# A recurrent attention block with two feed-forward layers: scaling in front of the scores, first loads and gate rows moved, the third group's keys transposed before the first weight splits of the second layer

### What is the reference?

```python
for t in range(S):
    m_new = np.maximum(f_gate[:, :, t] + m, i_gate[:, :, t])
    f_stab = np.exp(f_gate[:, :, t] + m - m_new)
    i_stab = np.exp(i_gate[:, :, t] - m_new)
    m = m_new
    C = f_stab[:, :, None, None] * C + i_stab[:, :, None, None] * np.einsum('bhd,bhe->bhde', vt, kt)
    n = f_stab[:, :, None] * n + i_stab[:, :, None] * kt
    h_tilde = np.einsum('bhde,bhe->bhd', C, qt)
    nq = np.einsum('bhd,bhd->bh', n, qt)[:, :, None]
    denom = np.maximum(np.abs(nq), 1.0)
    y[:, :, t] = 1.0 / (1.0 + np.exp(-o_gate[:, :, t])) * h_tilde / denom
# x: y as [1536, 320]
rms = np.sqrt(np.mean(x * x, axis=-1, keepdims=True) + 1e-06)
xn = x / rms * rms_g
g = xn @ w_gate                                   # 320 -> 1536
x2 = (g / (1.0 + np.exp(-g)) * (xn @ w_val)) @ w_out   # 1536 -> 320
h = x2 @ w_in                                     # 320 -> 2048
y = (np.maximum(h, 0.0) + alpha * np.minimum(h, 0.0)) @ w_out2
```

### Which lines change?

Five things change. In the merged order the scaling of a group's normalised rows (`scale` of group g-1) stands in front of the scores (`S` of group g) instead of behind them; the opening keeps its old order. The first tile has marks of its own (`FIRST_MARKS`), which put the gate rows of the next tile one item or a few later. The first `w_in` loads wait for 17 instead of 18 pieces and no longer for the low part of w_out. The queries and keys of the third group of tile 1 are loaded before the first `w_out2` load instead of behind it. In every tile but the last, VectorE transposes the third group's keys behind the last hidden block of the first layer and in front of the two weight splits that stand there (the first two of the second layer), instead of early in the second layer.

```diff
--- before.py
+++ after.py
@@ -60,8 +60,8 @@
 ATT = [("rows", n) for n in range(N_ROWS)] + [("gates", 0)]
 for _g in range(G):
 
-    ATT += [("qT", _g), ("kT", _g)] + [("norm", _g - 1)] * (_g > 0) + [("D0", _g), ("D1", _g), ("S", _g)]
-    ATT += [("scale", _g - 1)] * (_g > 0) + [("state", _g), ("inter", _g), ("intra", _g)] + [("norm", _g)] * (_g == G - 1)
+    ATT += [("qT", _g), ("kT", _g)] + [("norm", _g - 1)] * (_g > 0) + [("D0", _g), ("D1", _g)]
+    ATT += [("scale", _g - 1)] * (_g > 0) + [("S", _g), ("state", _g), ("inter", _g), ("intra", _g)] + [("norm", _g)] * (_g == G - 1)
 ATT += [("scale", G - 1)] + [("xT", g) for g in range(G)]
 MLP = [("gate", 0), ("val", 0)]
 for _j in range(1, J1):
@@ -75,13 +75,16 @@
 MARKS = [(0, 0), (2, 0), (10, 6), (14, 7), (34, 22), (35, 23), (37, 24), (38, 25), (57, 37), (58, 37), (68, 38), (69, 40), (71, 40)]
 
 
-def merged():
+FIRST_MARKS = [(0, 0), (6, 0), (11, 6), (15, 6), (16, 7)] + MARKS[4:]
+
+
+def merged(marks):
 
 
     out, k = [], 0
     for n, item in enumerate(MLP):
         out.append(("mlp", item))
-        (n0, k0), (n1, k1) = [pair for pair in zip(MARKS, MARKS[1:]) if pair[0][0] <= n + 1][-1]
+        (n0, k0), (n1, k1) = [pair for pair in zip(marks, marks[1:]) if pair[0][0] <= n + 1][-1]
         due = k0 + (k1 - k0) * (n + 1 - n0) // (n1 - n0)
         while k < due:
             out.append(("att", ATT[k]))
@@ -102,6 +105,9 @@
 PIECE_BEHIND = [("inter", 0), ("scale", 0), ("inter", 1), ("scale", 1), ("inter", 2)]
 
 OPENING = [a for a in ATT if a[0] != "xT"] + [("xT", G - 1)]
+for _g in range(1, G):
+    OPENING.remove(("scale", _g - 1))
+    OPENING.insert(OPENING.index(("S", _g)) + 1, ("scale", _g - 1))
 for _g in range(G - 1):
     OPENING.insert(OPENING.index(("intra", _g + 1)) + 1, ("xT", _g))
 
@@ -113,14 +119,14 @@
 KEEP_GATE = 5
 LATE_BEHIND = [1] + list(range(2, 2 * (len(PIECES) - EARLY) + 1, 2))
 
-MERGED = merged()
+MERGED = merged(MARKS)
 EPILOGUE = [("mlp", m) for m in MLP]
 PROLOGUE = []
 for _a in OPENING:
     PROLOGUE.append(("att", _a))
     PROLOGUE += [("weights", (k,)) for k, at in enumerate(PIECE_BEHIND) if at == _a]
 FIRST = []
-for _item in MERGED:
+for _item in merged(FIRST_MARKS):
     FIRST.append(_item)
     if _item[0] == "mlp":
         FIRST += [("weights", (EARLY + k,)) for k, at in enumerate(LATE_BEHIND) if MLP.index(_item[1]) == at]
@@ -522,14 +528,14 @@
             load_qk(1, 1)
             spread_m(1, 1)
 
-            sp.wait_ge(s_w_hi, len(PIECES))
+            sp.wait_ge(s_w_hi, len(PIECES) - 1)
             sp.wait_ge(s_wgv_lo, 2 * NPC)
             sp.wait_ge(s_wv_lo, NPC)
-            sp.wait_ge(s_wo_lo, NPC)
             for p in range(2):
                 load_win(p, p)
+            load_qk(1, 2)
+            sp.wait_ge(s_wo_lo, NPC)
             load_w2(0, 0, 0)
-            load_qk(1, 2)
             spread_m(1, 2)
             stream(0)
             store(0)
@@ -767,6 +773,12 @@
                 return vec.transpose(dst[:, :, :].rearrange("p c (t b) -> p c b t", b=4),
                                      src.rearrange("p (c b f) -> p c b f", c=PAIRS, b=4)[:, :, :, 0:QS])
 
+            def keys(n):
+
+                dve.wait_ge(s_load_kd, 64 * (n - G + 1))
+                dve.wait_ge(s_S_mm, BACK + 2 * n)
+                blocks(kT, kd).then_inc(s_kT, 1)
+
             def att(what, g, t):
                 n = G * t + g
                 if what == "rows":
@@ -777,10 +789,8 @@
                     dve.wait_ge(s_load_qd[n % 2], 64 * ((n - G) // 2 + 1))
                     dve.wait_ge(s_inter_mm, BACK + n)
                     blocks(qT, qd(n)).then_inc(s_qT, 1)
-                elif what == "kT" and not opening(t):
-                    dve.wait_ge(s_load_kd, 64 * (n - G + 1))
-                    dve.wait_ge(s_S_mm, BACK + 2 * n)
-                    blocks(kT, kd).then_inc(s_kT, 1)
+                elif what == "kT" and g < G - 1 and not opening(t):
+                    keys(n)
                 elif what == "S":
                     for half in range(2):
                         dve.wait_ge(s_S_mm, BACK + 2 * n + half + 1)
@@ -848,6 +858,8 @@
                     dve.wait_ge(s_hid_lo, BACK + n - 1)
                     vec.scalar_tensor_tensor(hid[:, p], u[:, :], 0.5, GV[1][:, 0:TW], ALU.mult, ALU.mult).then_inc(s_hid, 1)
                     if j == J1 - 1:
+                        if t < NT - 1:
+                            keys(G * (t + 1) + G - 1)
                         split_win(t, 0)
                         split_win(t, 1)
                 elif what == "x2":
```

### Where does the old version spend its time?

The page is one execution under the profiler, slowest core; times in us unless marked ns, Lnnn a source line. Parts: engine busy times, 40 slices in busy tenths (PEclk is TensorE's granted clock), DMA queues, the critical chain, the costliest instruction groups (busy, mean ns, idle before and its releaser), DMA issues.

```text
span 487.9 us, 8981 instructions
## 1 busy us (share of the span) xinstructions
PE 468.7 (96%) x3053; PEld 451.2 (92%) x3053; DVE 327.2 (67%) x640; ACT 215.1 (44%) x546; POOL 238.0 (49%) x255
## 2 busy tenths in 40 slices
PE   7998899989999999998999999998999999999996
PEld 5887899979999999998999999998999999988996
DVE  7585984958887554669888564578889532237563
ACT  2352455353645424155745424245655422245652
POOL 6431556726657225335657324245666422235673
PEclk9999999997999999999999999999999999999999
DMA  7867446172444593222454394214443310004563
GB/s 115 176 127 164 132 118 202 40 193 47 116 114 117 107 145 93 68 66 74 110 119 115 102 155 114 68 26 103 120 117 91 96 37 0 1 12 120 135 125 100
DMA packets 83129, 49.82 MB, mean 102 GB/s; under 512 B 43508, under 2 KB 81932, under 8 KB 83084
## 3 DMA queue, kind: packets, MB, share of 16 engines
q1 hardware_dynamic: 82940, 49.08, 42.4%
q10 hardware_dynamic: 144, 0.16, 0.1%
HBM read 47.23 MB, written 2.00 MB: 101 GB/s over the span
## 4 chain that ended last, share of the span: by engine, by line
PE 71%; DVE 14%; issue 6%; POOL 3%; ACT 3%; DMA 2%; SPq 0%; DVEq 0%; ACTq 0%; POOLq 0%
PE bank L1127 36%; PE bank L1140 15%; PE bank L1143 7%; PE bank L1086 4%; DVE u L866 2%; PE bank L1074 2%; DMA shared<-in_moe_w_out 2%; PE bank L1022 2%; DVE xr L820 2%; DVE xn L827 1%; DVE win L836 1%; PE bank L1081 1%; PE bank L1097 1%; POOL w L975 1%; PE bank L1179 1%
## 5 line engine op out<-in xcount | busy, mean ns | idle before, releaser
L983 POOL TENSOR_TENSOR hidT<-hid,hidT 128x384 fp32r<-128x384 f32 x112 | 117.7, 1051 | 196.8 <-ACT hidT L606 196.7
L606 ACT CAST hidT<-hid 128x384 fp32r<-128x384 f32 x112 | 57.4, 513 | 118.7 <-DVE hid L849 77.4
L1127 PE MATMUL bank<-x2T,win 128*128 128x384 f32 x512 | 102.1, 344 | 1.9 <-DVE win L836 1.1
L1127 PEld LDWEIGHTS bank<-x2T,win 128*128 128x128 f32 x512 | 90.0, 193 | 3.4 <-DVE win L836 2.1
L843 DVE SCALAR_TENSOR_TENSOR u<-th,bank 128x384 f32<-128x384 f32 x48 | 26.5, 552 | 75.9 <-ACT th L631 75.9
L1127 PE MATMUL bank<-xT,wg 128*128 128x384 f32 x384 | 75.3, 338 | 2.0 <-DVE u L843 2.0
L1127 PE MATMUL bank<-xT,wv 128*128 128x384 f32 x384 | 75.5, 339 | 0.6 <-DVE hid L849 0.6
L1127 PEld LDWEIGHTS bank<-xT,wg 128*128 128x128 f32 x384 | 65.6, 188 | 3.8 <-DVE u L843 2.3
L1127 PEld LDWEIGHTS bank<-xT,wv 128*128 128x128 f32 x384 | 66.7, 188 | 1.6 <-DVE hid L849 0.9
L1140 PE MATMUL bank<-w,hidT 128*128 128x320 f32 x360 | 63.6, 312 | 1.3 <-POOL w L975 1.2
L975 POOL TENSOR_TENSOR w<-shared,w 128x320 fp32r<-128x320 f32 x60 | 53.3, 888 | 14.2 <-ACT w L625 14.2
(11 more groups left out here) (138 smaller groups left out, 630.0 us busy)
## 6 DMA issues: line engine op xcount, KB each, us to landing
shared<-in_moe_w_out SPq DMA_DIRECT2D x38, 320.0 KB, 5.4
shared<-in_moe_w_in SPq DMA_DIRECT2D x34, 256.0 KB
dx<-m_rows SPq DMA_DIRECT2D x9, 512.0 KB, 4.1
shared<-in_moe_w_in SPq DMA_DIRECT2D x34, 128.0 KB
k_in<-in_k SPq DMA_DIRECT2D x12, 160.0 KB, 4.3
v_in<-in_v SPq DMA_DIRECT2D x12, 160.0 KB, 4.6
o_in<-in_o_gate SPq DMA_DIRECT2D x12, 160.0 KB, 4.4
shared<-in_moe_w_gate SPq DMA_DIRECT2D x6, 256.0 KB
```

What stands on the lines that cost most here:

```text
L606: a.copy(hidT[:, i % NH, 0], hid[:, i % 2]).then_inc(s_hid_hi, 1)
L983: gp.tensor_tensor(hidT[:, i % NH, 1], hid[:, i % 2], hidT[:, i % NH, 0].bitcast(F32), ALU.subtract).then_inc(s_hid_lo, 1)
L1127: last = te.matmul(dst, w[:, blk, col:col + P], x[:, part, xb, :], start=(n == 0), stop=(n == len(terms) - 1))
```

### How long did it take before?

| | |
|---|---|
| median of 3 runs | 489.53 us (487.44 to 491.53) |
| the profiled execution | 489.75 us, span 487.9 us |
| PE busy | 468.7 us (96%) |
| DVE busy | 327.2 us (67%) |
| POOL busy | 238.0 us (49%) |
| ACT busy | 215.1 us (44%) |
| DMA | 49.82 MB, mean 102 GB/s |

### Did it help?

Run time went up by 1.2%.

The changed kernel takes 495.88 us (495.63 to 496.42, four executions) beside 490.27 us for the kernel before: a ratio of 1.0124, 95% interval 1.0077 to 1.0171. It is slower by 1.2%; 483.8 us was forecast. The profiled execution took 495.73 us with a span of 493.9 us.

What follows compares the result with a forecast made beforehand. TensorE was taken to bound the kernel, busy 110.36 of 111.90 us in a middle tile. From 489.5 us, 4.5 for the first tile's change of layer and 1.2 for scaling and keys were subtracted: 483.8 us, range 480.5 to 488.5.

Steps and rivals of the forecast that it cites:

- The early loads: First tile's change of layer: 2.1 us of TensorE idle and probably the slow clock go, about 4.5 of 5.4 us.
- The times named for the w_out2 load: First tile's change of layer: load keeps its place, about 96, and is expected by 101 to 103.
- The scaling and the keys: Three tiles: key transposition fills VectorE's 1.19 us wait, scaling leaves before x2; 0.4 us each, about 1.2 us.
- The danger named as the strongest: Keys not landed, weight splits wait, idle and slow clock return, up to 1.5 us more per tile: 494 us; over-1%-slower chance 0.08.
- the later gate rows: Start of the first tile: they relieve VectorE; nothing counted for it.

### Why was the prediction wrong?

The time was forecast at 483.8 us, a gain of 5.7, and came out at 495.88 against 490.27 us. The main cause is a term that the forecast didn't have: with the scaling put in front, the scores of a group fall one place back among the attention's items, the second group's behind one whole product of the feed-forward layers and the third group's behind two. The new order alone made the kernel before 8.5 us slower (499.07 against 490.59 us, the same session), and putting only the scores back to their place in the changed kernel took it from 495.88 to 488.78 us.

How a place in a list costs 2.4 to 2.8 us per tile, step by step in the second tile, which begins 0.7 us later than before: the scores times decays are done 4 us later; the transfer that overwrites the decay buffer waits for them and is issued at 221.17 instead of 217.05; GpSimd waits for it and masks the next group's decays from 225.06 to 227.95 instead of from 221.23 to 224.24; VectorE's operation on the denominators, 128 x 8 elements, takes 1.26 us instead of 0.17 beside it; VectorE's next weight split, third in the second layer, is late; TensorE waits 1.99 us for it instead of 0.38, and once its clock falls to 1.2 GHz for 3.4 us. This is shown from both sides: the kernel before with nothing but the masking held back to that place took 495.37 us, with 1.24 us for the same operation, 1.60 instead of 0.49 us for another in front of it and a 2.45 us wait; and the changed kernel with the masking left out took 490.64 us with 0.16 and 0.90 us. Some 0.7 us per tile remain without the masking. They go with the late scores of the third group: in their old place TensorE had them to work on until GpSimd's part of a w_out2 block was ready, and without them it stands 0.88 us for it. No run isolates this wait.

The same collision also takes most of the gain of the first tile. There the stretch from the last value product of the first layer to the third product of the second took 16.76 us before, 16.10 us in the changed kernel (with a 1.28 us operation and a 2.23 us wait), 14.15 us with the whole order put back and 14.4 us with only the scores put back.

Point by point:

- The early loads were judged right in size. Forecast: the wait for the first w_out2 load, 2.1 us of TensorE idle and most of 3.4 us of slow clock go, 4.5 us in all. With the loads moved alone the kernel took 486.03 instead of 490.59 us, and the first tile 115.4 instead of 120.1 us. The times named for the w_out2 load were too early: it was issued at 99.4, not about 96, and ScalarE had it at 104.8, not by 101 to 103; 0.44 us of TensorE's 2.1 us stayed.
- The scaling and the keys were to give 0.4 us in each of three tiles. This is the step that failed. It said that the products of scores and decays come to the place that the scaling leaves, priced that as an exchange on VectorE, and stopped there; what waits for those products, the transfer into the buffer of the decays that they read and the masking behind it, was not followed. In its place stood 2.8 and 2.4 us more in the two middle tiles, and about 2 us at the first tile's change of layer. The early scaling with the scores kept in place measured 490.37 against 490.87 us, nothing that can be told from zero. The keys gave nothing either: their 1.1 us do fit into VectorE's idle time in front of the splits, but the middle tiles with the keys alone took 111.98 and 111.95 us against 111.90, so VectorE's crowded stretch, which they left, was not what set the pace of those tiles.
- The danger named as the strongest, keys that have not landed, was real but not in the changed kernel. With the keys alone, VectorE waited 7.03 us and the kernel took 498.44 us; with keys and early loads, 2.27 us and 493.66 us; with the gate rows later as well, none and 489.42 us. The 494 us named there came close to the measured time by another way.
- For the later gate rows nothing was counted. In front of late loads they cost and return about the same (488.95 us alone, slightly faster than before). Beside early loads they only cost: 488.73 against 486.03 us. They are one reason, beside the late scores, why the first tile kept nothing of what the loads gained there.

The timed medians in the order in which the parts can be stacked, before 490.3 to 490.9 us: loads 486.0, and gate rows 488.7, and keys 489.4, and order 495.9 us. The last step is 6.5 us, more than the whole loss of 5.6 us, and the first is the only one that gains.

### What carries over to other kernels?

Where several engines walk one merged list, moving an item forward moves its neighbours back by one slot; price the neighbours by what waits for them over two or three hops, buffers and transfers included, and not only by the engine that runs them. A transposition, split or copy put in front of work that TensorE needs must have its transfer landed by then in every tile, and the first tile is the one where it has not. Take such a change apart before it is kept: here one part of it alone gave 486.0 us, and the four together 495.9.

### What did the runs show of the hardware?

- A VectorE operation can be held up by GpSimd for many times its own length. The masking is two GpSimd instructions of 1.3 to 1.6 us. The TENSOR_SCALAR on 128 x 8 elements took 0.17 us when GpSimd was idle and, in thirteen of the fourteen profiles (the other leaves the masking out), 1.24 to 1.29 us when it began during one of the two; each time it ended 0.02 to 0.04 us behind that one, at 227.97 and 227.95 in the changed kernel, at 230.44 and 230.41 with the masking held back. The kernel before has this too, one group earlier, where TensorE doesn't wait for it (1.26 us, at 204.94). The Trainium skill, page "SBUF — State Buffer", section "Who interferes with whom", says that VectorE in its two-port modes, which that kind of operation can enter, and GpSimd take a shared pair of ports for a whole instruction and the other one blocks; by that rule the trace agrees, with the numbers above.
- Combined operations with two SBUF inputs (SCALAR_TENSOR_TENSOR) are held up in the same way. The first one on the denominators, 128 x 8, took 0.17 us alone, 0.44 and 1.09 us in the middle tiles of the changed kernel, each time ending 0.03 us behind a masking instruction. The one that makes xr, 128 x 320, took 0.48 to 0.49 us alone and 1.60 us with the masking held back, where it began within the first masking instruction. In the changed kernel's second tile it began together with the second masking instruction, at 226.31; there it kept its 0.48 us, and that masking instruction took 1.63 us where the first took 1.29. The RECIPROCAL behind them kept its 0.20 us, within the masking too: at 206.97 in the changed kernel.
- The clock can fall after the same idle time or not. At the end of the opening TensorE stands 2.0 us for the last group's rows in the timelines read. The clock then went to 1.2 GHz for 3.4 us at 42 to 44 us in four of fourteen profiles (the changed kernel, the early scaling with and without the loads, the masking held back), though the opening is the same in all. In the changed kernel it fell after a wait of 1.99 us in the second tile, and not after 2.23 us in the first and 2.61 us in the third. One such stretch costs up to about 1.7 us (an estimate, half of 3.4 us of TensorE at work), so a difference of that size between two single profiles in the first layer of the first tile says nothing on the change. Longer waits cost more: after the 3.5 us of idle with early loads and keys it was 10.2 us at 1.2 GHz, and in the 8.7 us of idle with the keys alone the clock fell while TensorE still stood and was at 1.2 GHz for 13.7 us.
